# Kernel study: the opening of an attention and two-layer kernel put in another order

**Profile.** One profiled execution on the slowest core, in us unless ns is written; L12 is line 12 of the kernel. 1 busy time (PEld: TensorE's weight loads), 2 busy tenths in 40 slices (PEclk: granted clock), 3 DMA queues, 4 the chain that ended last, 5 costly groups with the idle time before them and its releaser, 6 DMA issues.

```text
span 715.6 us, 12902 instructions
## 1 busy us (share of the span) xinstructions
PE 708.2 (99%) x4718; PEld 678.1 (95%) x4718; DVE 477.4 (67%) x848; ACT 410.4 (57%) x842; POOL 391.2 (55%) x400
## 2 busy tenths in 40 slices
PE   8999999999999999999999999999999999999998
PEld 7879999999999998999999999999999999999998
DVE  5987777767777777746966554645555699754650
ACT  6997777677777776674634343344433487245340
POOL 3785554544455455885848976849566947300000
PEclk9999999999999999999999999999999999999999
DMA  8826654655555435224223423505226765896812
GB/s 321 293 104 220 218 210 177 201 197 207 194 177 189 177 133 179 84 95 154 89 104 107 168 95 107 184 30 185 85 101 243 266 231 193 319 324 207 278 67 89
DMA packets 57562, 125.25 MB, mean 175 GB/s; under 512 B 4768, under 2 KB 31136, under 8 KB 57504
## 3 DMA queue, kind: packets, MB, share of 16 engines
q1 hardware_dynamic: 55392, 121.33, 48.3%
q10 hardware_dynamic: 2112, 3.15, 1.3%
HBM read 75.04 MB, written 34.21 MB: 153 GB/s over the span
## 4 chain that ended last, share of the span: by engine, by line
PE 94%; DMA 3%; DVE 2%; ACT 0%; issue 0%; POOL 0%; SPq 0%; POOLq 0%
PE banks L693 37%; PE banks L854 18%; PE banks L679 15%; PE banks L644 12%; PE banks L630 4%; DMA early<-in_early 2%; PE banks L665 2%; PE banks L596 2%; PE banks L597 2%; PE banks L615 1%; PE banks L577 1%; DMA ln_bits<-solu 1%; PE banks L613 0%; DVE stats L1260 0%; PE banks L663 0%
## 5 line engine op out<-in xcount | busy, mean ns | idle before, releaser
L693 PE MATMUL banks<-xs_hi,w_hi 128*128 128x384 f32 x504 | 169.5, 336 | 0.0
L693 PE MATMUL banks<-xs_hi,w_lo 128*128 128x384 f32 x504 | 169.3, 336 | 0.0
L693 PE MATMUL banks<-xs_lo,w_hi 128*128 128x384 f32 x504 | 169.1, 336 | 0.0
L693 PEld LDWEIGHTS banks<-xs_hi,w_hi 128*128 128x128 f32 x504 | 94.7, 188 | 0.5 <-DVE xs_lo L1291 0.3
L693 PEld LDWEIGHTS banks<-xs_lo,w_hi 128*128 128x128 f32 x504 | 94.7, 188 | 0.0
L693 PEld LDWEIGHTS banks<-xs_hi,w_lo 128*128 128x128 f32 x504 | 94.7, 188 | 0.0
L679 PE MATMUL banks<-lnt_hi,wout_hi 128*128 128x256 f32 (+1 forms) x288 | 85.2, 296 | 0.0
L854 PE MATMUL banks<-lot_hi,wo_hi 128*128 128x384 f32 x252 | 84.7, 336 | 0.0
L854 PE MATMUL banks<-lot_hi,wo_lo 128*128 128x384 f32 x252 | 84.5, 335 | 0.0
L854 PE MATMUL banks<-lot_lo,wo_hi 128*128 128x384 f32 x252 | 84.4, 335 | 0.0
L872 ACT ACTIVATE g_sum<-banks 128x384 f32<-128x384 f32 x84 | 41.2, 490 | 74.6 <-PE banks L693 58.5
(11 more groups left out here) (116 smaller groups left out, 1723.4 us busy)
## 6 DMA issues: line engine op xcount, KB each, us to landing
lot_raw<-unit_scratch SPq DMA_DIRECT2D x63, 384.0 KB, 4.7
qk_raw<-in_qk SPq DMA_DIRECT2D x28, 768.0 KB, 4.1
unit_scratch<-st_sums SPq DMA_DIRECT2D x18, 576.0 KB, 4.8
ln_bits<-solu SPq DMA_DIRECT2D x30, 256.0 KB, 2.5
fold_bits<-fold SPq DMA_DIRECT2D x28, 256.0 KB, 2.3
unit_scratch<-st_even SPq DMA_DIRECT2D x18, 384.0 KB, 2.5
unit_scratch<-st_odd SPq DMA_DIRECT2D x18, 384.0 KB, 3.2
w_raw<-in_wb SPq DMA_DIRECT2D x12, 512.0 KB, 3.5
```

The costliest lines, as they stand in the source:

```text
L693: last = mm(ps[n % 2], w_of[l][:, k * P:(k + 1) * P], x_of[r][:, k * HALF:(k + 1) * HALF], start=start and k == 0 and i == 0, stop=k == 1 ...
```

**Starting point.**

- time, median of 3 runs: 718.61 us (718.37 to 719.29)
- profiled execution, own time: 717.54 us
- its span, first to last instruction: 715.6 us
- PE (matmul) busy: 708.2 us, 99%
- DVE busy: 477.4 us, 67%
- ACT busy: 410.4 us, 57%
- POOL busy: 391.2 us, 55%
- chain that ended last, by engine: PE 94%, DMA 3%, DVE 2%
- granted TensorE clock: 1.00 throughout

**Reference program.**

```python
def reference(q, k, v, moe_w_in, moe_w_out, moe_g_ln, moe2_w_gate, moe2_w_val, moe2_w_out):
    # q, k, v: (4, 8, 576, 64)
    scores = matmul(q, k.T) / sqrt(64)                     # window of 128, causal, ALiBi bias
    attn = softmax(where(mask, scores + bias, -1e9))
    x = matmul(attn, v)  -> (2304, 512)                    # all heads of a token side by side
    h = x @ moe_w_in                                       # (2304, 1024)
    solu = h * softmax(h)
    x = (layernorm(solu) * moe_g_ln) @ moe_w_out           # (2304, 512)
    g = x @ moe2_w_gate                                    # (2304, 1536)
    return (g * sigmoid(g) * (x @ moe2_w_val)) @ moe2_w_out
```

**Change tried.** The order of the opening on all engines.

- SyncE: the constants are sent for behind the first keys and queries of tile 1; those of tile 2 go to a buffer of their own (`early2`), without a wait and ahead of piece 1; tile 3's first half comes before piece 4.
- TensorE: the scores of tiles 1 and 2 take the place of most `keep_warm` products; those of tiles 2 and 3 are two products of 128 columns each (two key buffers), their group 0 into banks 4 and 5. `hidden(0)` starts with the products that need only the high halves of `w_in`, and every `hidden` waits for `x_hi` first and for `x_done` only before its third product.
- ScalarE: pieces 5, 6 and 7 come later, `exp_scores(3, 0)` earlier.
- VectorE: the low half of piece 3 goes to GpSimd; `x_lo_part` and `find_max` of later tiles move up.
- GpSimd: piece 3 is added; the scaling of piece 5 is two calls with `scale_probs(2, 0)` between them; the low halves of pieces 4 to 7 follow `scale_probs(3, 0)`, those of 6 and 7 `scale_probs(3, 1)`, and piece 7 comes after `split_qk(4, 1, 0)`. Low halves of `w_in` are written 256 columns at a time.

```diff
@@ -252,8 +253,15 @@
 
         s_view, h_view = (x.rearrange("p a (b s k) -> p (a b) s k", b=2, s=2) for x in (scores, ps_h))
 
+        spare_view = banks[:, 4:6, :].rearrange("p a (b s k) -> p (a b) s k", b=2, s=2)
+
+        def a_is(a, tiles):
+            return isinstance(a, int) and a in tiles
+
         def score_view(a, g):
 
+            if a_is(a, (2, 3)) and g == 0:
+                return spare_view
             return h_view if isinstance(a, int) and a < 2 and g else s_view
 
         Q, Q_POS = 1, 2
@@ -272,7 +280,7 @@
 
         def win_lo(n):
 
-            return (win_lo_pool, win_lo_pool, win_lo_dve, win_lo_dve)[n], (1, 2, 1, 2)[n]
+            return (win_lo_pool, win_lo_pool, win_lo_dve, win_lo_pool)[n], (1, 2, 1, 3)[n]
 
         def qk_units(a, g):
 
@@ -340,10 +348,10 @@
                              first_d[g, :, 0:slots * P]).then_inc(early_in[0][g], 16)
 
             def load_early(t, g):
-                n, into = t % 2, early[g]
-                wait(sp, scores_ready, 2 * (t - 1) + g + 1 if t > 1 else 0)
-                into = into[:, 0:E_MASK, :] if n == 0 else into[:, E_MASK + 1:E_SLOTS, :]
-                sp.dma_start(into.rearrange("p s k -> p (s k)"), early_d[t - 1, g]).then_inc(early_in[n][g], 16)
+                if t == 3:
+                    sp.wait_ge(scores_ready, 2 + g + 1)
+                into = (None, early[g][:, E_MASK + 1:E_SLOTS, :], early2[g], early[g][:, 0:E_MASK, :])[t]
+                sp.dma_start(into.rearrange("p s k -> p (s k)"), early_d[t - 1, g]).then_inc(early_in[t][g], 16)
 
             def load_qk(t, g):
                 sp.wait_ge(qk_done, qk_units(t - 1, g))
@@ -389,25 +397,25 @@
             def opening():
                 load_first(0, E_MASK + 1)
                 load_first(1, E_MASK)
-                sp.dma_start(const[:, :], const_d).then_inc(const_in, 16)
                 load_early(1, 0)
                 load_early(1, 1)
+                sp.dma_start(const[:, :], const_d).then_inc(const_in, 16)
                 load_piece(0)
+                load_early(2, 0)
+                load_v(0, 0)
                 load_piece(1)
-                load_v(0, 0)
+                load_early(2, 1)
                 load_piece(2)
-                load_early(2, 0)
                 load_piece(3)
+                load_v(1, 1)
+                load_early(3, 0)
                 load_piece(4)
-                load_early(2, 1)
-                load_piece(5)
                 for g in range(2):
                     load_last_k(g)
+                load_piece(5)
+                load_early(3, 1)
                 load_piece(6)
-                load_v(1, 1)
-                load_early(3, 0)
                 load_piece(7)
-                load_early(3, 1)
                 load_qk(4, 0)
                 load_v(2, 0)
                 load_qk(4, 1)
@@ -564,18 +572,28 @@
                               early[g][:, E_K[0][i], :], start=True, stop=True)
                 last.then_inc(scores_ready, 1)
 
-            def early_scores(a, g):
+            def early_scores(a, g, heads=range(4)):
 
                 u = 2 * a + g
-                pe.wait_ge(early_in[a % 2][g], 16 * (a // 2 + 1))
-                wait(pe, selected, u if u > 4 else u - 1)
-                into = ps_h if a < 2 and g else scores
-                for i in range(4):
+                pe.wait_ge(early_in[a][g], 16)
+                if a != 2 or g:
+                    pe.wait_ge(selected, u - 1 if a != 2 else u - 2)
+                into = ps_h if a < 2 and g else banks[:, 4:6, :] if a > 1 and g == 0 else scores
+                for i in heads:
                     at = into[:, i // 2, i % 2 * 256:(i % 2 + 1) * 256]
-                    even, odd = E_K[0][i], E_K[1][i]
-                    keys = early[g][:, even:odd + 1:odd - even, :]
-                    last = mm(at, early[g][:, E_Q[a % 2][i], :], keys, start=True, stop=True)
-                last.then_inc(scores_ready, 1)
+                    if a == 1:
+                        even, odd = E_K[0][i], E_K[1][i]
+                        keys = early[g][:, even:odd + 1:odd - even, :]
+                        last = mm(at, early[g][:, E_Q[1][i], :], keys, start=True, stop=True)
+                        continue
+                    other = early[g][:, E_MASK + 1:E_SLOTS, :] if a == 2 else early[g][:, 0:E_MASK, :]
+                    of_odd = [n - E_MASK - 1 for n in (E_Q[1][i], E_K[1][i])]
+                    queries = early2[g][:, E_Q[0][i], :] if a == 2 else other[:, of_odd[0], :]
+                    for odd in range(2):
+                        keys = early2[g][:, E_K[0][i], :] if odd == 0 else other[:, of_odd[1], :]
+                        last = mm(at[:, odd * P:(odd + 1) * P], queries, keys, start=True, stop=True)
+                if heads[-1] == 3:
+                    last.then_inc(scores_ready, 1)
 
             def qk_scores(a, g):
 
@@ -632,15 +650,39 @@
                                       start=of_p is p_own, stop=of_p is sides[-1][1])
                 last.then_inc(x_ready, 1)
 
+            def first_pass(c, l, r, n):
+
+                return mm(ps_h[:, n, :], xt[l][:, c, :], win[r][:, c, n * 512:(n + 1) * 512],
+                          start=c == 0 and l == 0 and r == 0, stop=c == CM - 1 and r == 1)
+
+            def first_of_hi(chunks):
+
+                for c in chunks:
+                    pe.wait_ge(win_hi, c + 1)
+                    for l in range(2):
+                        if c == 0 and l == 1:
+                            pe.wait_ge(x_done, 1)
+                        for n in range(2):
+                            first_pass(c, l, 0, n)
+
+            def first_of_lo():
+
+                for n in range(2):
+                    for c in range(CM):
+                        if n == 0:
+                            pe.wait_ge(*win_lo(c))
+                        last = first_pass(c, 0, 1, n)
+                    last.then_inc(h_ready, 1)
+
             def hidden(t, n, odd, chunks=range(CM)):
 
-                if n == 0 and chunks[0] == 0:
-                    pe.wait_ge(x_done, t + 1)
+                if n == 0:
+                    pe.wait_ge(x_hi, t + 1)
                     wait(pe, solu_done, t)
                 for c in chunks:
-                    if is_at(t, 0) and n == 0:
-                        pe.wait_ge(*win_lo(c))
                     for k, (l, r) in enumerate(PASSES):
+                        if n == 0 and c == 0 and k == 2:
+                            pe.wait_ge(x_done, t + 1)
                         last = mm(ps_h[:, n, :], xt[l][:, c, :], win[r][:, c, n * 512:(n + 1) * 512],
                                   start=c == 0 and k == 0, stop=c == CM - 1 and k == 2)
                 if chunks[-1] == CM - 1:
@@ -778,27 +820,28 @@
                 keep_warm(7)
                 first_scores(0)
                 first_scores(1)
-                keep_warm(6)
                 early_scores(1, 0)
+                early_scores(1, 1)
                 pe.wait_ge(const_in, 16)
                 transpose_probs(0, 0)
-                early_scores(1, 1)
+                early_scores(2, 0, range(0, 2))
                 transpose_probs(0, 1)
-                keep_warm(4)
+                early_scores(2, 0, range(2, 4))
                 attend(0, 0)
-                early_scores(2, 0)
+                early_scores(2, 1)
                 pe.wait_ge(selected, 4)
-                hidden(0, 0, 0, range(0, 1))
+                pe.wait_ge(x_hi, 1)
+                first_of_hi(range(0, 2))
                 transpose_probs(1, 0)
-                hidden(0, 0, 0, range(1, CM))
-                hidden(0, 1, 0)
+                first_of_hi(range(2, CM))
+                first_of_lo()
                 transpose_probs(1, 1)
-                early_scores(2, 1)
+                early_scores(3, 0)
                 attend(1, 1)
                 transpose_probs(2, 0)
-                early_scores(3, 0)
                 hidden(1, 0, 1)
                 hidden(1, 1, 1)
+                pe.wait_ge(selected, 7)
                 transpose_ln(0, 0, 0)
                 transpose_probs(2, 1)
                 early_scores(3, 1)
@@ -806,8 +849,9 @@
                 transpose_ln(0, 1, 0)
                 hidden(2, 0, 0)
                 transpose_probs(3, 0)
+                hidden(2, 1, 0, range(0, 2))
                 transpose_ln(1, 0, 1)
-                hidden(2, 1, 0)
+                hidden(2, 1, 0, range(2, CM))
                 transpose_ln(1, 1, 1)
                 transpose_probs(3, 1)
 
@@ -1083,25 +1127,25 @@
                 copy_prev(2, 0, 0)
                 piece(4)
                 exp_scores(2, 0)
-                split_last_k(0)
                 copy_prev(2, 1, 0)
                 exp_hidden(0, 0)
-                piece(5)
+                split_last_k(0)
                 x_hi_part(1, 1)
                 exp_scores(2, 1)
                 copy_prev(3, 0, 1)
                 split_last_k(1)
-                piece(6)
+                piece(5)
```

(60 more changed lines are left out.)

**Predicted.** TensorE bounds the span, in the opening with ScalarE and GpSimd; the first output product, at 53.68 us, counts. Weight 3.9 us late, about half a microsecond absorbed by gaps: taken as +3.3 us, 721.9 us, range 717.8 to 725.0.

**After the run.** Slower: a run takes 1.4% more time than it did.

| | before | changed |
|---|---|---|
| time, median | 718.82 us (718.37 to 719.29, 4 runs) | 728.78 us (727.14 to 729.23, 4 runs) |
| ratio | | 1.0138, 95% interval 1.0125 to 1.0150 |
| span of the profiled execution | 715.6 us | 726.6 us |
| first output product on TensorE | 53.68 us | 63.44 us |

The account below looks back on a forecast made before the run.

Parts of the forecast that it names:

- The tail behind the last scaling: GpSimd: two low halves of w_out and one split follow tile 3's last scaling, about 7.4 us; weight whole 3.9 us after 53.68.
- The time of the last scaling: GpSimd's last scaling of tile 3's probabilities: 1.5 us earlier leaves 2.4 us of loss, 1.5 us later makes 5.4.
- ScalarE's wait for `find_factor(1, 1)`: ScalarE's normalise may be held another 1 to 2 us, as GpSimd's call now stands behind piece 4 and a split.
- likeliest case: Whole kernel: 3.3 us slower, 721.9 us, through the late output weight; chance of slower 0.65.
- The gains: ScalarE's 1.2 us wait for scores and hidden(2)'s 1.1 us for x go; the piece 1 delay, about 2 us, uses up ScalarE's.
- The other side: Earlier TensorE start and exp_scores(3, 0) bring the last scaling 6 us forward, GpSimd fills idle time: near 716.5; chance of faster 0.20.

**Why the prediction was right in its direction and wrong in its size.**

Forecast was 721.9 us (717.8 to 725.0), 3.3 us slower, because GpSimd would finish the output weight too late. Measured was 728.78, 10.0 us slower. **The main cause is the order of GpSimd's list: the low halves of the output weight behind tile 3's scalings, and `find_factor(1, 1)` behind piece 4 and a split.** Put alone into the kernel before, that order took 729.55 us against 718.09. With pieces 4 and 5 ahead of tile 3's first scaling, `find_factor` ahead of the splits of tile 4, and all else of the change kept, the time was 721.10 us, a loss of 0.39% instead of 1.38%.

- *The tail behind the last scaling was right.* The forecast was 7.4 us from the end of GpSimd's last scaling of tile 3's probabilities to the whole weight, and from that a delay of 3.9 us if the scaling kept its old time. The scaling ended at 55.9 us and the weight was whole at 63.3: 7.4 us. From the start of that scaling to the first output product it is 8.55 us now (54.89 to 63.44) and was 4.53 (49.15 to 53.68), so the tail delays the product by 4.0 us. (TensorE's wait for the weight, 3.78 us, is another quantity; that it is near 3.9 is chance.) With piece 7 ahead of the last split the first output product came 2.29 us earlier. That kernel took 725.86 us against 718.09, a loss of 7.8 us instead of 10.0, though by the times alone this is hardly clear of noise.
- *The time of the last scaling was the step that failed.* It was forecast within 1.5 us of its old start and came 5.7 us late (54.89 instead of 49.15 us); with the 4.0 us of the tail that makes the 9.76 us by which the first output product is late. The term in it that was mis-sized is ScalarE's wait for `find_factor(1, 1)`: 1 to 2 us forecast, 4.64 us measured. Tile 3's second exponentials began at 52.52 instead of 46.37 us, 6.15 us late; without those 4.64 it would be 1.5 us, as far as the forecast went. `find_factor`'s input was ready at 43.97 us, nearly as before (43.70), but GpSimd, which had idled 4.44 us until 40.51, then worked off a scaling, a 1.29 us part, piece 4 (2.40) and a split (2.6) in order and reached it at 47.93. ScalarE has `normalise(1)`, piece 7 and tile 3's second exponentials in that order behind it, so the wait went on into the last scaling. With that one call moved ahead of piece 4 the wait was 0.82 us and the kernel took 725.84 us against 718.09, a loss of 7.8 us instead of 10.0. The forecast named this wait, but kept it out of the 3.3 us of its likeliest case.
- *TensorE's clock was left out.* Before, it was granted in full throughout. Behind TensorE's wait of 3.78 us it was 0.58 on average from 64 to 68 us, mostly 1.2 instead of 2.4 GHz, and the first 24 output products took 4.43 us instead of 2.98: 1.45 us. The Trainium skill, "TensorE: Matmul & The Clock Gate", Part 1, says that the throttled state is the default and activity releases it; the trace agrees, with these 4.43 us right behind a wait.
- *The gains were judged rightly.* ScalarE lost its 1.2 us wait for the early scores and got a 1.26 us wait for piece 1, whose load now stands behind more data (2 us was the estimate). `hidden(2)` did start earlier (41.19 instead of 43.33 us), and none of it helped, since GpSimd and ScalarE came late behind it.
- *The other side*, a last scaling 6 us earlier because GpSimd fills its idle time, did not come: the change took out of that idle time just the work that could have filled it. With pieces 4 and 5 placed there, they ran from 36.45 to 41.14 us, and the scaling behind them began at 41.46 instead of 40.51.

A loss of 0.39%, 3.0 us, remained with GpSimd's pieces early. Part of it is traced. Moving ScalarE's piece 7 behind tile 3's second exponentials as well gave 720.66 us against 718.44, a loss of 2.2 us. TensorE still waited 2.6 us there, because a small VectorE addition stood still during GpSimd's piece 6, and behind that wait its clock fell. That is the profiled execution; in seven of ten the mean clock of the span was a little below full, in the other three it was full and the time 719.3 us, so the slower clock is worth some 1.4 us by estimate. The rest was not separated. Putting ScalarE's list back as well, with the loads, TensorE and VectorE as changed, gave 721.95 us and a new wait of 1.9 us, and so decided nothing.

**What to carry to other kernels.**

When filler work is moved behind urgent work on an in-order engine, look at what the engine did in the gap that the filler leaves: here it idled 4.4 us waiting for its input and then did the filler in front of the next urgent call. Count the filler's time against every urgent call that now stands behind it (here `find_factor` as well as the whole weight), and follow a short call like `find_factor` (about 1 us of work) through every engine that waits for it. For a wait of some microseconds on TensorE, allow for a slower clock behind it: 1.4 to 1.5 us here where it came, nothing where it did not.

**What the runs showed that was not expected.**

**One short VectorE addition stands still for as long as a GpSimd instruction runs, and others do not.** The addition of 1e-9 to 4 columns takes 0.16 to 0.17 us in most of its executions. In the kernel with GpSimd's pieces early and ScalarE's piece 7 moved it took 1.99 us, from 48.85 on, and ended at 50.84; GpSimd's subtraction over 1024 columns ended at 50.81. With `find_factor` alone moved ahead of piece 4 it took 1.98 us and ended at 52.93, GpSimd's piece 5 at 52.89. The kernel before has the same once, in DVE's and POOL's timelines:

```profile
16.48 1.42 DVE L1212 TENSOR_SCALAR pden<-psumrow 128x4 f32<-128x4 f32 x1
```

```profile
13.20 4.68 POOL L1590 TENSOR_TENSOR win_lo<-stage,win_hi 128x1024 fp32r<-128x1024 f32 x2 [11.51 <-ACT fold L872]
```

The one ends at 17.90, the other at 17.88. In the changed kernel, where that subtraction is written 256 columns at a time, the same addition took 0.22 us at 17.83; in the kernel with piece 7 ahead of the split, with the same subtractions, it took 0.80 us. The same operation over one column is not held up. In the kernel before it started 15 times of 18 while GpSimd worked and never took more than 0.14 us, here inside a subtraction of GpSimd that runs from 40.41 to 42.77:

```profile
42.28 0.14 DVE L1261 TENSOR_SCALAR hden<-hsum 128x1 f32<-128x1 f32 x1
```

The Trainium skill, "SBUF — State Buffer", section "SBUF: two separate sides", says that VectorE and GpSimd share a pair of ports as "an exclusive lock, not a bandwidth split", held for a whole instruction; on VectorE's side it names instructions in a mode that uses two ports, or with two inputs in SBUF. The ends above agree with the lock; which mode the addition ran in no run here shows.

**The clock takes part of what an earlier start gains, and not behind every such wait.** With piece 7 ahead of the split GpSimd had the weight whole at 60.43 us, 2.86 us earlier than in the changed kernel (63.29), and TensorE no longer waited for it. But the first output product came only 2.29 us earlier (61.15 instead of 63.44), since TensorE was itself late: its clock was 0.58 from 56 to 60 us, after waits of 4.0 and 1.7 us further up. In the changed kernel, after waits of 4.0 and 1.8 us for the same things, it was 1.00. The stretch in the changed kernel, then in the one with piece 7 first:

```profile
56.00:60.00 4.00, 3.66 (x48) 3.28 (x46) 3.50 (x8) 3.84 (x7) 3.92 (x3) 1.00 0.02 4
```

```profile
56.00:60.00 4.00, 4.00 (x30) 3.77 (x30) 2.63 (x6) 2.71 (x7) 4.00 (x2) 0.58 0.02 4
```

Behind the start it was the other way round: the 24 output products took 2.97 us, against 4.43 in the changed kernel. So one profiled execution does not tell what the clock does behind a wait; the ten executions of one kernel above, three at full clock and 1.4 us faster than the other seven, show the same.
